# Making the high and low parts of q and k from one transposed copy in SBUF

**Profile.** The page is one execution under the profiler, slowest core; times in us unless marked ns, Lnnn a source line. Parts: engine busy times, 40 slices in busy tenths (PEclk is TensorE's granted clock), DMA queues, the critical chain, the costliest instruction groups (busy, mean ns, idle before and its releaser), DMA issues.

```text
span 986.2 us, 17893 instructions
## 1 busy us (share of the span) xinstructions
PE 885.7 (90%) x5873; PEld 805.5 (82%) x5873; DVE 621.5 (63%) x1041; ACT 494.4 (50%) x905; POOL 162.4 (16%) x176
## 2 busy tenths in 40 slices
PE   4888998999989817999999999999993899999998
PEld 3777887888878707898898989999882899999997
DVE  3788888888888784866767667576765424223322
ACT  2767676767667523755646565575654112011111
POOL 2223322232223111101111020111101211011000
PEclk9999999999999957999999999999997899999999
DMA  6112122132110046986878778697765120121000
GB/s 133 35 33 61 45 56 48 32 72 56 32 48 1 31 137 220 341 281 228 296 229 272 246 246 280 222 302 225 244 248 181 44 65 24 40 64 43 21 22 22
DMA packets 132206, 128.78 MB, mean 131 GB/s; under 512 B 58064, under 2 KB 103248, under 8 KB 132176
## 3 DMA queue, kind: packets, MB, share of 16 engines
q1 hardware_dynamic: 125488, 105.84, 34.8%
q0 software_dynamic: 6688, 22.55, 6.9%
HBM read 113.95 MB, written 14.42 MB: 130 GB/s over the span
## 4 chain that ended last, share of the span: by engine, by line
PE 74%; DVE 13%; issue 6%; ACT 3%; DMA 2%; POOL 1%; DVEq 0%; SPq 0%; ACTq 0%; POOLq 0%
PE ps L794 17%; PE ps L796 17%; PE ps L795 17%; PE ps L737 5%; PE ps L711 5%; PE ps L694 2%; PE ps L674 2%; DVE probsT_lo L1268 2%; PE ps L685 2%; PE ps L701 1%; PE ps L703 1%; PE ps L671 1%; DVE w_lo L1393 1%; PE ps L787 1%; DVE q_hl L1192 1%
## 5 line engine op out<-in xcount | busy, mean ns | idle before, releaser
L1393 DVE TENSOR_TENSOR w_lo<-raw,w_hi 128x1024 fp32r<-128x1024 f32 x152 | 182.2, 1223 | 73.1 <-ACT w_hi L1024 72.8
L1024 ACT CAST w_hi<-raw 128x1024 fp32r<-128x1024 f32 x152 | 155.5, 1051 | 49.8 <-PE ps L796 49.8
L794 PE MATMUL ps<-xT_hi,ffn_w_hi 128*128 128x256 f32 x432 | 123.3, 285 | 3.5 <-DVE xT_lo L1493 1.8
L795 PE MATMUL ps<-xT_lo,ffn_w_hi 128*128 128x256 f32 x432 | 122.8, 284 | 0.0
L796 PE MATMUL ps<-xT_hi,ffn_w_lo 128*128 128x256 f32 x432 | 122.7, 284 | 0.0
L794 PE MATMUL ps<-xT_hi,w_hi 128*128 128x256 f32 x384 | 109.9, 286 | 1.9 <-DVE xT_lo L1401 1.9
L796 PE MATMUL ps<-xT_hi,w_lo 128*128 128x256 f32 x384 | 109.7, 286 | 0.0
L795 PE MATMUL ps<-xT_lo,w_hi 128*128 128x256 f32 x384 | 109.7, 286 | 0.0
L1246 DVE TENSOR_REDUCE negmax<-ps 128x1 f32<-128x768 f32 x96 | 91.5, 954 | 25.7 <-PE ps L703 18.5
L1268 DVE TENSOR_TENSOR probsT_lo<-ps,probsT_hi 128x384 fp32r<-128x384 f32 x192 | 97.5, 549 | 10.1 <-ACT probsT_hi L991 9.3
L794 PE MATMUL ps<-w_hi,hT_hi 128*128 128x512 f32 x248 | 98.9, 399 | 2.8 <-DVE hT_lo L1451 2.8
(11 more groups left out here) (176 smaller groups left out, 1813.5 us busy)
## 6 DMA issues: line engine op xcount, KB each, us to landing
raw<-in_moe_w SPq DMA_DIRECT2D x152, 512.0 KB, 4.6
qk<-in_q SPq DMA_DIRECT2D x32, 192.0 KB, 2.9
expert_out<-y_sb POOLq DMA_DIRECT2D x12, 512.0 KB, 3.6
f_raw<-in_ffn_w SPq DMA_DIRECT2D x3, 1536.0 KB, 11.5
qk<-in_k SPq DMA_DIRECT2D x16, 192.0 KB, 3.3
vals<-in_v SPq DMA_DIRECT2D x16, 192.0 KB, 3.2
x<-x_pair SPq DMA_DIRECT2D x8, 384.0 KB, 3.1
out<-y_sb SPq DMA_DIRECT2D x6, 512.0 KB, 2.8
```

The source lines that it names most:

```text
L794: pe.matmul(dst, a_hi, b_hi, start=first, stop=False)
L795: pe.matmul(dst, a_hi, b_lo, start=False, stop=False)
L1024: act.copy(w_part(0, c), raw[:, c, :]).then_inc(s_split_a, 1)
L1393: dve.tensor_tensor(w_part(1, c), raw[:, c, :], w_part(0, c).bitcast(F32), ALU.subtract).then_inc(s_split_d, 1)
```

**Old kernel.**

| what | value |
|---|---|
| median of 3 runs | 988.87 us (987.51 to 988.88) |
| profiled execution | 988.54 us, its span 986.2 us |
| mean granted TensorE clock | 0.971 |
| 100 to 300 us: busy of 200 us | PE 180.2, DVE 165.3, ACT 138.9, POOL 54.3 us |
| CL of successive heads ends on the chain of waits at | 166.75 + 1.27, 186.77 + 1.27, 206.91 + 1.27 us |
| whole span, busy | PE 90%, DVE 63%, ACT 50%, POOL 16% |

**Task.**

```python
# q, k, v: (2, 8, 768, 64); centroids: (8, 16, 64)
q_n = q / (norm(q) + 1e-06);  k_n = k / (norm(k) + 1e-06);  c_n = centroids / (norm(centroids) + 1e-06)
q_assign = argmax(einsum('bhsd,hcd->bhsc', q_n, c_n), -1)
k_assign = argmax(einsum('bhsd,hcd->bhsc', k_n, c_n), -1)
mask = q_assign[:, :, :, None] == k_assign[:, :, None, :]
scores = where(mask, matmul(q, k.T) / sqrt(64), -1e9)
attn = exp(scores - max(scores)); attn = attn / (sum(attn) + 1e-09)
x = matmul(attn, v)        # 16 heads, reshaped to 1536 x 512
# then: top-2 of 8 experts, relu(x @ w1[e]) @ w2[e], weighted
# then: max(x @ a, x @ b, x @ c) @ w_out
```

**Patch.** q and k of a head are loaded once (two transfers in place of three) and turned once, by T1A and T1B, into a buffer `qkT` in SBUF for each of the two heads of a pair. From there GpSimd makes four high parts, and VectorE makes the low parts in two operations of 64x768 in place of four of 64x384. The marks lie in 80 columns of their own, and OHA and OHB, in place of QA, QB, KA and KB, turn these alone; ScalarE copies q's and k's marks (16x384 each) out of the bank. The first scores of a head are no longer late in their slot: they come at its start, behind waits for the parts of the new head. The core of the diff:

```diff
             return ((this_head(T1B), this_head(CL)),
-                    (None, this_head(QA)),
-                    (this_head(QB), this_head(KA)),
-                    (this_head(KB), None),
+                    (None, this_head(OHA)),
+                    (this_head(OHB), None),
+                    (None, None),
                     (turn_last(0), turn_last(1)),
...
-                for at, src in ((0, q_pd), (AUG, q_pd), (AUG + D, k_pd)):
+                for at, src in ((0, q_pd), (D, k_pd)):
...
-            def double_high(h, head):
-
-
-                pool.wait_ge(s_top, 4 * head + 2)
-                zero = zeros[0:D, 0:1].to_broadcast([D, S])
-                pool.tensor_tensor(q_hl[h][0:D, :], q_top[h][0:D, :].bitcast(F32), zero, ALU.add).then_inc(s_dup, 1)
-                pool.wait_ge(s_dup, 2 * head + 1)
-                pool.wait_ge(s_top, 4 * head + 4)
-                pool.tensor_tensor(k_lh[h][D:P, :], k_top[h][0:D, :].bitcast(F32), zero, ALU.add).then_inc(s_dup, 1)
-                pool.wait_ge(s_dup, 2 * head + 2)
+            def high_parts(h, head, turned):
+
+
+                pool.wait_ge(s_mfree, turned + 1)
+                scale = q_scale[0:D, :].to_broadcast([D, S])
+                zero = zeros[D:P, 0:1].to_broadcast([D, S])
+                qT, kT = qkT[h][0:D, :], qkT[h][D:P, :]
+                pool.tensor_tensor(q_top[h][0:D, :], qT, scale, ALU.mult).then_inc(s_dup, 1)
+                pool.wait_ge(s_dup, 4 * head + 1)
+                pool.tensor_tensor(k_lh[h][D:P, :], kT, zero, ALU.add).then_inc(s_dup, 1)
+                pool.wait_ge(s_dup, 4 * head + 2)
+                pool.tensor_tensor(k_top[h][0:D, :], kT, zero, ALU.add).then_inc(s_dup, 1)
+                pool.wait_ge(s_dup, 4 * head + 3)
+                pool.tensor_tensor(q_hl[h][0:D, :], qT, scale, ALU.mult).then_inc(s_dup, 1)
+                pool.wait_ge(s_dup, 4 * head + 4)
...
-                        if what == QA:
+                        if what == OHA:
                             pe.wait_ge(s_hot, 2 * head + 2)
                         for t in range(HT):
-                            tile = HT * (what in (QB, KB)) + t
-                            a = 0 if what in (QA, QB) else AUG + D
-                            mm = pe.transpose(bank[0:AUG, t * P:(t + 1) * P], qk[h][:, tile, a:a + AUG], ident)
+                            tile = HT * (what == OHB) + t
+                            mm = pe.transpose(bank[0:MARKS, t * P:(t + 1) * P],
+                                              qk[h][:, tile, 2 * D:2 * D + MARKS], ident)
                     mm.then_inc(s_mfull, 1)
+
+            def head_ready(head, marked):
+
+                pe.wait_ge(s_dup, 4 * head + 4)
+                pe.wait_ge(s_low, 2 * head + 2)
+                pe.wait_ge(s_top, 2 * head + 2)
+                pe.wait_ge(s_mfree, marked + 1)
...
-                    if more_scores(u, i + 2) and not late(i):
+                    if more_scores(u, i + 2):
+                        if first_of_head(i + 2):
+                            h = (i + 2) // QT % 2
+                            head_ready(2 * u + (1 if h else 2), marked_at(u, h))
                         scores(i + 2)
...
-                    if more_scores(u, i + 2) and late(i):
-
-                        pe.wait_ge(s_mfree, around(u, i - 1)[0][0][-1] + 1)
-                        pe.wait_ge(s_dup, 4 * u + (4 if i + 2 == QT else 6))
-                        scores(i + 2)
...
-                    half = what in (T1B, QB, KB)
+                    half = what in (T1B, OHB)
                     at = slice(half * HALF, (half + 1) * HALF)
                     if what in (T1A, T1B):
-                        act.copy(qkT[:, at], bank[:, 0:HALF]).then_inc(s_mfree, 1)
-                    elif what in (QA, QB):
-
-                        act.activation(q_top[h][:, at], bank[0:AUG, 0:HALF], ACT.Copy,
-                                       scale=q_scale[0:AUG, :]).then_inc(s_top, 1)
+                        if what == T1A and not (isinstance(head, int) and head < 2):
+                            act.wait_ge(s_dup, 4 * head - 4)
+                            act.wait_ge(s_low, 2 * head - 2)
+                        act.copy(qkT[h][:, at], bank[:, 0:HALF]).then_inc(s_mfree, 1)
                     else:
-                        act.copy(k_top[h][:, at], bank[0:AUG, 0:HALF]).then_inc(s_top, 1)
+                        act.activation(q_top[h][D:AUG, at], bank[0:C, 0:HALF], ACT.Copy, scale=MASK).then_inc(s_top, 1)
+                        act.copy(k_top[h][D:AUG, at], bank[K_MARK:MARKS, 0:HALF]).then_inc(s_mfree, 1)
...
-                    elif what not in (T1A, T1B):
-                        qk_low(h, head, what, use_bank(number))
-
-            def qk_low(h, head, what, bank):
-
-                dve.wait_ge(s_top, 4 * head + what - QA + 1)
-                half = what in (QB, KB)
-                at = slice(half * HALF, (half + 1) * HALF)
-                if what in (QA, QB):
-                    ins = dve.scalar_tensor_tensor(q_hl[h][D:P, at], bank[0:D, 0:HALF], SCALE,
-                                                   q_top[h][0:D, at].bitcast(F32), ALU.mult, ALU.subtract)
-                else:
-                    ins = dve.tensor_tensor(k_lh[h][0:D, at], bank[0:D, 0:HALF],
-                                            k_top[h][0:D, at].bitcast(F32), ALU.subtract)
-                ins.then_inc(s_mfree, 1)
+
+            def q_low(h, head):
+
+                dve.wait_ge(s_dup, 4 * head + 1)
+                dve.scalar_tensor_tensor(q_hl[h][D:P, :], qkT[h][0:D, :], SCALE, q_top[h][0:D, :].bitcast(F32),
+                                         ALU.mult, ALU.subtract).then_inc(s_low, 1)
+
+            def k_low(h, head):
+
+                dve.wait_ge(s_dup, 4 * head + 2)
+                dve.tensor_tensor(k_lh[h][0:D, :], qkT[h][D:P, :], k_lh[h][D:P, :].bitcast(F32),
+                                  ALU.subtract).then_inc(s_low, 1)
...
+                    if i in (2, 3) or i in (QT + 2, QT + 3) and more_scores(u, SLOTS):
+                        to = 1 if i < QT else 0
+                        (q_low if i % QT == 2 else k_low)(to, 2 * u + 2 - to)
```

More of the change, by code:

```diff
@@ L83, in cluster_attention_moe_ffn @@
     AUG = D + C
+    K_MARK = 64
+    MARKS = K_MARK + C
     TURNED = D + 2 * E
@@ L182, in cluster_attention_moe_ffn @@
         attn = ExitStack()
-        qk = [sb(f"qk{h}", [P, QT, 2 * AUG + D], at=attn) for h in range(2)]
+        qk = [sb(f"qk{h}", [P, QT, 2 * D + MARKS], at=attn) for h in range(2)]
         vals = [sb(f"vals{h}", [P, QT, D], at=attn) for h in range(2)]
         v_parts = [sb(f"v_parts{h}", [P, QT, 2, D], F32R, at=attn) for h in range(2)]
-        qkT = sb("qkT", [P, S], at=attn)
+        qkT = [sb(f"qkT{h}", [P, S], at=attn) for h in range(2)]
         q_top = [sb(f"q_top{h}", [AUG, S], F32R, at=attn) for h in range(2)]
@@ L254, in cluster_attention_moe_ffn @@
         s_ptl = sem("probsT_low_ready")
-        s_top = sem("qkT_high_ready")
-        s_dup = sem("qkT_high_doubled")
+        s_top = sem("q_marks_ready")
+        s_dup = sem("qkT_high_parts_ready")
+        s_low = sem("qkT_low_parts_ready")
         s_vsp = sem("v_parts_ready")
@@ L325, in use_bank @@
             return ps[:, 7 - number, :] if isinstance(number, int) and number < HEADUSES else misc
-        T1A, T1B, CL, QA, QB, KA, KB = range(7)
-        HEADUSES = 7
-        TURN = 7
+        T1A, T1B, CL, OHA, OHB = range(5)
+        HEADUSES = 5
+        TURN = 5
         PROLOGUE = HEADUSES + 1
@@ L365, in slot_uses @@
                     (next_head(T1B), next_head(CL)),
-                    (None, next_head(QA)),
-                    (next_head(QB), next_head(KA)),
-                    (next_head(KB), None),
+                    (None, next_head(OHA)),
+                    (next_head(OHB), None),
+                    (None, None),
                     (turn(0), turn(1)),
@@ L410, in more_scores, with first_of_head, turned_at, marked_at @@
             return i < SLOTS or not (isinstance(u, int) and u == PAIRS - 1)
-        def late(i):
-            return i + 2 in (QT, SLOTS)
+        def first_of_head(i):
+            return i in (QT, SLOTS)
+        def turned_at(u, h):
+            return around(u, QT * (1 - h))[0][0][-1]
+        def marked_at(u, h):
+            return around(u, QT * (1 - h) + 2)[0][0][-1]
         def xp_bank(half):
@@ L481, in next_pair @@
                 load_v(0, 2 * u + 2)
-                sp.wait_ge(s_mfull, PROLOGUE + 6 if first else USES * u + (PROLOGUE + FIRST_USES - USES + 6))
+                sp.wait_ge(s_mfull, PROLOGUE + 4 if first else USES * u + (PROLOGUE + FIRST_USES - USES + 4))
                 load_qk(1, 2 * u + 3)
@@ L540, in _ @@
         def _(pool):
+            for h in range(2):
+                pool.memset(qk[h][:, :, 2 * D:2 * D + MARKS], 0.0).then_inc(s_zero, 1)
             pool.memset(zeros[:], 0.0).then_inc(s_zero, 1)
-            pool.wait_ge(s_zero, 1)
```

(32 more changed lines are left out.)

**Effect.** Slower: a run takes 6.2% more time than it did.

The changed kernel takes 1050.28 us (median of 4 runs, 1047.33 to 1052.19) against 988.88 us before: a ratio of 1.062, with an interval of 1.0591 to 1.0649. It is 61 us slower; the prediction of 993 us, with a range from 978 to 1000 us, had the direction and missed the size.

A forecast was written before the change was run, and what follows sets the result against it. The prediction took VectorE and the hand-overs around it to set the pace, busy 165 of 200 us. Some 0.3 us more a head, times 15 heads, added about 4 to 5 us: 993 us, range 978 to 1000 us.

The forecast's parts named there:

- 0.5 us of scaling that moved behind a maximum: On VectorE, x_pair's and the gate's scaling, before done ahead of the first scores' maximum, now precedes the next low parts.
- Then wait about 0.8 us for the new head's first scores: After k_low, VectorE waits about 0.8 us for scores needing k_low; their maximum starts at about 179.9 us, against 180.11.
- GpSimd's four high parts cost nothing: GpSimd's four high parts take 5.8 us and start three slots ahead of need, so they cost nothing.
- ScalarE's copies did hold up one slot's low parts: Both copies of OHB stand ahead of one slot's high parts on ScalarE, so its low parts come no earlier than 174.23 us.
- The sum: Per head: low parts end at 175.25 us, then 3.9 us VectorE work, 0.8 us wait, and 0.5 us scaling after the maximum.
- the forecast 0.3 us: Net lengthening of each head, some 0.3 us, times 15 heads about 4 to 5 us.
- The way to the other side: If ScalarE's copies don't delay low parts, removed TensorE waits save about 0.8 us a head: near 977 us; faster: chance 0.3.
- The bank waits that were to be saved: TensorE's weight loads waited 18.5 and 8.4 us over eleven heads for bank uses, about 2.4 us a head, now removed.

**Why the prediction was wrong in its size.**

The direction, slower, was forecast, and so was the place: a head's path through the low parts, q_low, k_low and the new head's first scores. The size was 4 us and is 61 us. The direction was in part luck: the forecast had it from 0.5 us of scaling that moved behind a maximum, not from what made the loss.

**The main cause.** The change put the first scores of each new head at the start of their slot, ahead of that slot's transpositions on TensorE, and made them wait for k_low, which VectorE now does at the very end of the slot before. TensorE works in order, so it stands idle for 3.1 us in each of 15 heads, its granted clock falls to 1.2 GHz, and the work behind the scores runs late and slowly. Moving q_low and k_low one slot ahead in VectorE's order, with everything else of the change kept, took the kernel from 1050.3 to 990.3 us, level with the kernel before (1.0003, 0.9989 to 1.0018). Putting the scores back behind the transpositions instead gave 1015.5 us.

**"Then wait about 0.8 us for the new head's first scores" was the step that failed.** The forecast took VectorE to wait 0.8 us for those scores and then to find TensorE ready with the rest: maximum, scaling and low parts in a row, 2.5 us. VectorE waited 1.39 us, and from the start of that maximum to the end of the low parts it was 3.6 us (188.16 to 191.71 us), against 1.9 us before (180.11 to 182.00 us, the end of this operation):

```profile
180.99 1.01 DVE L1268 TENSOR_TENSOR probsT_lo<-ps,probsT_hi 128x384 fp32r<-128x384 f32 x2
```

The turned outputs that the scaling needs and the transpositions that the low parts need had not begun when VectorE came to wait for that maximum: they stand behind the scores on TensorE. A wait was priced on the engine that makes the value, not on the engine that stands in front of it with other work in its queue.

**The clock was left out altogether.** With 24 needless transpositions put into the wait, so that TensorE didn't stand still, the kernel took 1023.2 us: 27 us of the loss came back with the clock, which otherwise fell after the idle stretch. Behind the wait the six turned outputs took 1.20 us on the chain in place of 0.63, and the six transpositions 1.28 in place of 0.66 us.

**"GpSimd's four high parts cost nothing" was wrong, but isn't the main cause.** They were done in time, yet those that ran beside the marks held VectorE off where it reads two operands from SBUF: two steps of the marks went from 0.26 and 0.36 us to 1.02 and 0.62 us. q_low, too, took 1.32 us where it takes 0.95 us without GpSimd beside it (in the kernel with q_low one slot earlier), but what it met is GpSimd's split of v, which the kernel before has as well; there the low parts had one operand in PSUM. Together that is 1.4 us a head, and q_low and k_low together took no less than the four operations that they replaced (2.27 against 2.2 us). Starting the high parts only after the marks made the marks short again, lengthened q_low to 1.78 us and the wait to 3.6 us, and the kernel took 1048.3 us. That only moved the cost, so its share of the 61 us isn't shown by itself; in the sum below it is up to 1.4 of 4.1 us a head. With q_low and k_low one slot earlier that cost stays (VectorE is busy for 176.0 of 200 us against 165.3 before, about 1.1 us more a head), and yet the whole loss is gone. It is the likely reason why that kernel is level with the kernel before and not faster, though this is not shown: no run took GpSimd's share away alone.

**ScalarE's copies did hold up one slot's low parts, as forecast.** VectorE waited 1.48 us for ScalarE's high parts there, at 181.49 us. The sum took these low parts to come as far behind CL as before, and they came 1.0 us later (8.5 us after its start on the chain, against 7.5 us), about as much as the marks had grown; with GpSimd started after the marks they came at 7.4 us.

**The sum for one head**, from one CL to the next: 1.0 us more up to the low parts that wait for ScalarE, 0.8 us from their end to the first scores' maximum (5.65 against 4.86 us; the forecast had 4.7), 1.7 us to the next low parts' end, 0.8 us to the ones after, and 0.2 us less in the last stretch, together 4.1 us against the forecast 0.3 us.

**The way to the other side** (977 us if ScalarE's copies held nothing up) was not seen: even with q_low and k_low one slot earlier a head took 20.0 us, as before. The bank waits that were to be saved, 2.4 us a head, came back as 2.0 us of waits ahead of the turning of the marks.

**What to carry to other kernels.**

When a consumer is moved to an earlier place in an in-order engine, find the last instruction that makes its input, on the engine that makes it, and count what else stands in the consumer's queue behind the wait; the whole queue is late, not only the one value. Where the producer has work that can be done sooner without anything being lost, moving that is worth more than moving the consumer back: here it was 60 us against 35. And where TensorE comes to stand still, as here for 3.1 us, what follows at half clock has to be priced too: here it was 27 of 61 us.

**What the runs showed of the hardware.**

VectorE's operations with two inputs from SBUF waited while a GpSimd operation that reads SBUF ran, and those with one input, or with one input in PSUM, did not: in the head shown the marks' two-input steps took 1.02 and 0.65 us beside GpSimd, against 0.26 and 0.36 us in the kernel before, where GpSimd stood idle then, while the maximum over the marks (0.35 us) and the comparison out of PSUM (0.36 us) stayed as they were. It goes both ways: with GpSimd's start moved, its copy of v took 1.41 us where it had come on while q_low ran, and 1.00 us elsewhere. The Trainium skill states this on its page "SBUF — State Buffer", section "Who interferes with whom": a VectorE instruction with two SBUF inputs and a GpSimd instruction that reads SBUF block each other, and the later one waits. The traces agree, with a small difference in the size: q_low, 0.95 us alone, ended 0.81 us after the GpSimd operation that it met, both when that one split v (1.32 us) and when it made a high part (1.78 us), so 0.14 us of it had passed beside GpSimd.
